# Attention of a pair in four overlapped steps, masks made when needed, in a kernel of windowed attention and two expert mixtures

## What was changed

The order of attention becomes rounds t in which pair t is masked and its minimum taken, pair t-1 goes through exp and scaling, pair t-2 is turned, pair t-3 is weighed, pair t+2 is split and pair t+1 scored. Scores get three buffers in place of two; the turned weights keep two. Each mask is a step of the plan: the first ahead of the first pair, the others in rounds 0, 1 and 2. The embeddings' norms move to the start of the second expert, into another tile. The first four weight pieces are split at every third tick in place of every seventh. The chunks remain three tiles each; the first expert waits for the 12 pairs of its chunk, and each weight piece is waited for where it is used.

```diff
-    SB = 2 if near else 1
+    SB = 3 if near else 1
+    PB = 2 if near else 1
...
-    TURN_LAG, WEIGH_LAG = (1, 2) if near else (0, 0)
-    def attention_order():
...
-                yield ("score", g, p)
...
-            if TURN_LAG <= n < UNITS + TURN_LAG:
-                yield from turn(n - TURN_LAG)
...
-            if near and n < UNITS:
-                yield ("scale", g, p)
-            if n >= WEIGH_LAG:
-                yield from weigh(n - WEIGH_LAG)
...
+    def near_attention():
+
+        yield ("mask", 0)
+        yield ("split_qk", 0, 0, True, True)
+        yield ("score", 0, 0)
+        yield ("split_qk", 0, 1, True, True)
+        for t in range(UNITS + 3):
+            done = max(t - 3, 0) // PAIRS
+            if 1 <= t <= UNITS:
+                yield ("exp", *divmod(t - 1, PAIRS))
+            if t < UNITS:
+                yield ("min", *divmod(t, PAIRS))
+            if 1 <= t <= UNITS:
+                yield ("scale", *divmod(t - 1, PAIRS))
+            if 2 <= t < UNITS + 2:
+                yield from turn(t - 2)
+            yield ("tick", done)
+            if t >= 3:
+                yield from weigh(t - 3)
+                done = (t - 2) // PAIRS
+            yield ("tick", done)
+            if t + 2 < UNITS:
+                yield ("split_qk", *divmod(t + 2, PAIRS), True, True)
+            if t < UNITS and t % PAIRS == 1:
+                yield ("split_v", t // PAIRS)
+            if t < UNITS and t % (NB * PAIRS) == PAIRS + 1:
+                yield ("split_sinks", t // (NB * PAIRS))
+            if t in (0, 1, 2):
+                yield ("mask", t + 1)
+            if t + 1 < UNITS:
+                yield ("score", *divmod(t + 1, PAIRS))
+            yield ("tick", done)
...
+        if u == 0:
+            yield ("prepare",)
+        if near and u == loads[1]:
+            yield ("embeddings",)
...
-    plan = [("embeddings",), ("prepare",)]
...
-        if near and k % 7 == 6 and k // 7 < W1P:
-            plan.append(("split_w", 0, k // 7))
...
+    for k in range(ticks_until(needs(0) if near else G)):
+        go_on_attending()
+        if near and k % 3 == 2 and k // 3 < W1P:
+            plan.append(("split_w", 0, k // 3))
...
-            emb_in = acc[0:EB, max(CHUNKS) - 1, :]
+            emb_in = x1T[0:EB, :, :].rearrange("p k t -> p (k t)")
...
-                        wait_low_w(once, load_of[u], W1P - 1)
-                        once.wait_ge(x_lo, x_parts(FIRST[c + 1] - 1))
+                        once.wait_ge(x_lo, x_parts(needs(u) - 1))
...
+                        wait_low_w(once, load_of[u], k)
```

More of the change, by code:

```diff
@@ L61, in gated_sink_attention_moe_moe @@
     FPP = FT // W2P
+    near = is_near(n_sink, window)
     CHUNKS = [3, 3, 3, 3]
@@ L68, in gated_sink_attention_moe_moe @@
     chunk_of = [c for c in range(NC) for _ in range(CHUNKS[c])]
+    opener = [0 if c % 2 == 0 else EA - 1 for c in range(NC)]
     uses = []
     for c in range(NC):
-        experts = list(range(EA)) if c % 2 == 0 else list(range(EA))[::-1]
-        uses += [(c, e) for e in experts]
+        for e in (range(EA) if c % 2 == 0 else range(EA)[::-1]):
+            parts = [(0, CHUNKS[c])]
+            uses += [(c, e, t, n) for t, n in parts]
     loads = [u for u in range(len(uses)) if u == 0 or uses[u][1] != uses[u - 1][1]]
@@ L75, in gated_sink_attention_moe_moe, with tiles_of_use, cols_of_use, needs @@
     tiles_before = [0]
-    for c, _ in uses:
-        tiles_before.append(tiles_before[-1] + CHUNKS[c])
-    near = is_near(n_sink, window)
+    for use in uses:
+        tiles_before.append(tiles_before[-1] + use[3])
+    def tiles_of_use(u):
+        _, _, t, n = uses[u]
+        return range(t, t + n)
+    def cols_of_use(u):
+        _, _, t, n = uses[u]
+        return slice(t * P, (t + n) * P)
+    def needs(u):
+        c, _, t, n = uses[u]
+        return FIRST[c] + t + n
     KV = 2 if near else NB
@@ L124, in gated_sink_attention_moe_moe @@
     raw_no = {r: n for n, r in enumerate(raws)}
-    TURN_LAG, WEIGH_LAG = (1, 2) if near else (0, 0)
-    def attention_order():
[L131 to L162, removed]
-                yield ("score", g, p)
-                if not near:
-                    yield ("scale", g, p)
-            yield ("tick", max(n - WEIGH_LAG, 0) // PAIRS)
-            if TURN_LAG <= n < UNITS + TURN_LAG:
-                yield from turn(n - TURN_LAG)
-            yield ("tick", max(n - WEIGH_LAG, 0) // PAIRS)
-            if near and n < UNITS:
-                yield ("scale", g, p)
-            if n >= WEIGH_LAG:
-                yield from weigh(n - WEIGH_LAG)
-            yield ("tick", max(n - WEIGH_LAG + 1, 0) // PAIRS)
@@ new lines, in turn, with weigh @@
+    def turn(n):
+        g, p = divmod(n, PAIRS)
+        for r in range(len(rounds_of(g % NB))):
+            yield ("turn", g, p, r)
+        if has_sinks(g) and p % 2:
+            yield ("turn_sinks", g, p // 2)
+    def weigh(n):
+        g, p = divmod(n, PAIRS)
+        for r in range(len(rounds_of(g % NB))):
+            yield ("weigh", g, p, r)
+        if has_sinks(g) and p % 2:
+            yield ("weigh_sinks", g, p // 2)
+        if p % 2:
+            yield ("x_out", g, p // 2)
+    def near_attention():
[29 more added lines that the diff above has]
+            yield ("tick", done)
@@ new lines, in dense_attention @@
+    def dense_attention():
+        for pattern in mask_at:
+            yield ("mask", pattern)
+        for b in range(B):
+            for g in range(b * NB, (b + 1) * NB):
+                for p in range(PAIRS):
+                    yield ("split_qk", g, p, False, True)
+                yield ("split_v", g)
+            for n in range(b * NB * PAIRS, (b + 1) * NB * PAIRS):
+                g, p = divmod(n, PAIRS)
+                yield ("split_qk", g, p, True, False)
+                for kind in ("score", "min", "exp", "scale"):
+                    yield (kind, g, p)
+                yield from turn(n)
+                yield from weigh(n)
+                yield ("tick", (n + 1) // PAIRS)
@@ L176, in mixture_order @@
     def mixture_order(u):
-        c, e = uses[u]
+        c, e, t0, tiles = uses[u]
         last_of_chunk = u + 1 == len(uses) or uses[u + 1][0] != c
@@ L180, in mixture_order @@
         new_next = u + 1 in loads
+        assert not new_next or tiles * FT >= 4 * W1P - 2
+        if u == 0:
+            yield ("prepare",)
+        if near and u == loads[1]:
+            yield ("embeddings",)
         for f in range(FT):
@@ L191, in mixture_order @@
             yield ("tick",)
-        for t in range(CHUNKS[c]):
+        for t in tiles_of_use(u):
             for part in range(FT):
@@ L198, in mixture_order @@
                     yield ("logits_x1", FIRST[c] + t - 1)
-                at = t * FT + part
+                at = (t - t0) * FT + part
                 if new_next and at % 4 == 1 and at // 4 < W1P:
@@ L207, in mixture_order, with ticks_until @@
             yield ("logits_x1", G - 1)
-    plan = [("embeddings",), ("prepare",)]
-    attend = attention_order()
+    plan = [] if near else [("embeddings",)]
+    attend = list(near_attention() if near else dense_attention())
+    attended = [0]
     def go_on_attending():
[L213 to L222, removed]
-        if near and k % 7 == 6 and k // 7 < W1P:
-            plan.append(("split_w", 0, k // 7))
-        k += 1
-    for k in range(min(k // 7, W1P) if near else 0, W1P):
-        plan.append(("split_w", 0, k))
-    for c in range(NC):
-        mixture = [s for u in range(len(uses)) if uses[u][0] == c for s in mixture_order(u)]
+        while attend[attended[0]][0] != "tick":
+            plan.append(attend[attended[0]])
+            attended[0] += 1
+        attended[0] += 1
+    def ticks_until(tiles):
+        ahead = [s[1] for s in attend[attended[0]:] if s[0] == "tick"]
+        return 1 + next(k for k, done in enumerate(ahead) if done >= tiles) if ahead else 0
+    for k in range(ticks_until(needs(0) if near else G)):
+        go_on_attending()
+        if near and k % 3 == 2 and k // 3 < W1P:
+            plan.append(("split_w", 0, k // 3))
+    for k in range(0 if near else W1P):
+        plan.append(("split_w", 0, k))
+    u = 0
+    while u < len(uses):
+        together = [v for v in range(u, len(uses)) if needs(v) == needs(u)]
+        u = together[-1] + 1
+        ahead = ticks_until(needs(u)) if near and u < len(uses) else 0
+        mixture = [s for v in together for s in mixture_order(v)]
         total = sum(s[0] == "tick" for s in mixture)
-        ahead = 3 * PAIRS * CHUNKS[c + 1] if c + 1 < NC else 0
         ticks = given = 0
@@ L240, in gated_sink_attention_moe_moe @@
                 given += 1
-        if c + 2 == NC:
-            while go_on_attending() is not None:
-                pass
+    assert all(s[0] == "tick" for s in attend[attended[0]:])
     plan_no = {s: n for n, s in enumerate(plan)}
@@ L275, in tile_nth @@
     def tile_nth(u, t):
-        return tiles_before[u] + t + 1
```

(70 more changed lines are left out.)

## The program it belongs to

```python
# q, k, v: (2, 8, 768, 64); n_sink 4, window 128
scores = scale * np.matmul(q, k.transpose(0, 1, 3, 2))
keep = is_sink | in_window            # first 4 keys, or one of the last 128
scores = np.where(keep, scores, -1e9)
scores = scores - np.max(scores, axis=-1, keepdims=True)
a = np.exp(scores)
a = a / (np.sum(a, axis=-1, keepdims=True) + 1e-09)
attn_out = np.matmul(a, v)
x = np.ascontiguousarray(attn_out.transpose(0, 2, 1, 3)).reshape(B * S, H * D)   # 1536 x 512

# mixture 1: all 4 experts for every token, F = 1024
p = domain_probs / (domain_probs.sum(-1, keepdims=True) + 1e-09)
for e in range(4):
    out += p[:, e:e + 1] * (np.maximum(x @ w1[e], 0.0) @ w2[e])

# mixture 2 on that: the best of 8 experts by cosine with expert_emb / tau
expert_idx = np.argmax(logits, axis=1)
out[mask] = gate_w[mask, None] * (np.maximum(x[mask] @ w1[e], 0.0) @ w2[e])      # for each e
```

## The kernel as it stood

| | before |
|---|---|
| time, median of 3 runs | 921.7 us (917.49 to 923.97) |
| profiled execution, its own time | 922.45 us |
| span of the profile | 920.7 us |
| mean granted TensorE clock | 0.967 |
| PE busy (share of the span) | 842.8 us (92%) |
| VectorE (DVE) busy | 488.7 us (53%) |
| ScalarE (ACT) busy | 420.1 us (46%) |
| GpSimd (POOL) busy | 187.9 us (20%) |

### One profiled run, no edit

How to read it: one execution, slowest core, us unless ns; L and a number is a source line. 1 busy time by engine, 2 the same in 40 slices (tenths; PEclk the granted TensorE clock), 3 DMA queues, 4 the chain that set the end, 5 groups by cost and what they waited for, 6 DMA issues and landing times. The chain is left out here.

```text
span 920.7 us, 12603 instructions
## 1 busy us (share of the span) xinstructions
PE 842.8 (92%) x4464; PEld 750.7 (82%) x4464; DVE 488.7 (53%) x917; ACT 420.1 (46%) x833; POOL 187.9 (20%) x227
## 2 busy tenths in 40 slices
PE   2467999999999999999999999999992899999995
PEld 2457998989989899898989989989981687788884
DVE  2654666665266666436657523355426455747452
ACT  5565545544355463434546323234223455646351
POOL 6664622121031222112121100000002020121210
PEclk9967999999999999999999999999995899999999
DMA  5331525333033443304343210344204819638250
GB/s 169 115 114 57 170 97 177 111 120 129 35 122 96 149 161 104 103 23 137 107 134 126 83 67 16 119 153 126 81 23 137 286 56 351 236 126 325 63 198 24
DMA packets 48475, 115.72 MB, mean 126 GB/s; under 512 B 4919, under 2 KB 4935, under 8 KB 48400
## 3 DMA queue, kind: packets, MB, share of 16 engines
q1 hardware_dynamic: 44096, 104.25, 34.0%
q0 software_dynamic: 2576, 7.39, 2.4%
q10 hardware_dynamic: 1728, 3.15, 0.9%
HBM read 108.47 MB, written 7.08 MB: 125 GB/s over the span
## 5 line engine op out<-in xcount | busy, mean ns | idle before, releaser
L1243 PE MATMUL bank<-xTh,w1h 128*128 128x384 f32 x512 | 174.0, 340 | 1.5 <-DVE xTl L1031 1.5
L1245 PE MATMUL bank<-xTh,w1l 128*128 128x384 f32 x512 | 171.9, 336 | 0.0
L1244 PE MATMUL bank<-xTl,w1h 128*128 128x384 f32 x512 | 171.9, 336 | 0.0
L1243 PE MATMUL bank<-w2h,hTh 128*128 128x512 f32 x384 | 153.6, 400 | 0.0
L1244 PE MATMUL bank<-w2l,hTh 128*128 128x512 f32 x384 | 150.6, 392 | 0.0
L1245 PE MATMUL bank<-w2h,hTl 128*128 128x512 f32 x384 | 150.5, 392 | 0.0
L840 ACT ACTIVATE hTh<-bank 128x384 fp32r<-128x384 f32 x128 | 62.4, 489 | 143.7 <-PE bank L1245 143.4
L1045 DVE SCALAR_TENSOR_TENSOR hTl<-bank,hTh 128x384 fp32r<-128x384 f32 x128 | 70.8, 555 | 102.4 <-ACT hTh L840 102.0
L677 POOL TENSOR_TENSOR s_sb<-s_sb,expsum 128x520 f32<-128x520 f32 (+2 forms) x48 | 52.3, 1090 | 279.7 <-DVE expsum L1026 279.7
L803 ACT ACTIVATE s_sb<-s_sb,negmax 128x260 f32<-128x260 f32 (+2 forms) x96 | 46.6, 486 | 119.4 <-DVE negmax L1001 119.4
L1243 PEld LDWEIGHTS bank<-xTh,w1h 128*128 128x128 f32 x512 | 96.7, 189 | 2.4 <-issue 1.7
(11 more groups left out here) (184 smaller groups left out, 1462.7 us busy)
## 6 DMA issues: line engine op xcount, KB each, us to landing
ring_a<-w1a SPq DMA_DIRECT2D x52, 512.0 KB, 3.5
ring_a<-w2a SPq DMA_DIRECT2D x52, 512.0 KB, 3.6
ring_b<-w1b SPq DMA_DIRECT2D x32, 512.0 KB, 5.8
ring_b<-w2b SPq DMA_DIRECT2D x32, 512.0 KB, 8.5
raw_qk<-qk SPq DMA_DIRECT2D x48, 256.0 KB, 2.9
raw_v<-v SPq DMA_DIRECT2D x12, 256.0 KB, 3.0
x<-acc ACTq DMA_DIRECT2D x12, 256.0 KB, 2.0
raw_vs<-vsinks SPq DMA_DIRECT2D x2, 192.0 KB, 4.3
```

Source lines behind the costliest of these rows:

```text
L1243: eng.matmul(o, ah, bh, start=start, stop=False)
L1244: eng.matmul(o, ah, bl, start=False, stop=False)
L1245: return eng.matmul(o, al, bh, start=False, stop=stop)
```

## A guess before measuring

The prediction took idle time ahead of the first expert as the bound: 9 us earlier, about 1.5 us back for embeddings, 0.9 us for early scores, about 8 us in sum, giving 913.5 us, range 907 to 920.

## On the chip

The edit saved 0.51% of the run time.

The kernel after takes 917.0 us (median of 9 runs, 914.35 to 917.79); the kernel before, measured beside it, 920.5 us. The measured ratio is 0.9949 with a 95% interval of 0.9935 to 0.9964, so the change is worth 0.5%, or about 4.7 us; the two medians alone differ by 3.5 us.

What follows compares the result with a forecast made beforehand.

Steps and rivals of the forecast that it cites:

- its sum: Whole kernel: 9 us earlier first expert, about 1.5 us back for embeddings, 0.9 us for early scores; about 8 us gained.
- the right stretch: Before the first expert product, which starts at 81.29 us: only idle time there can be won; later TensorE never idles.
- The round: Attention ahead of the first expert: a round comes down from 4.9 to about 3.9 us, work plus remaining engine hops.
- the forecast's bad case: First rounds: crowded GpSimd holds back key loads, rounds stay 4.8 us, expert starts near 81; 924 us; slower given 0.06.
- The start's number: Kernel start: first score gains about 7 us, but GpSimd's 24 us of work puts round 4 near 29 us.
- 72 us: Start of the first expert, after ten rounds at 3.9 us and the last weighing: 9 us earlier than before.
- The embeddings: Ahead of the second expert: TensorE waits for VectorE after the first expert's last product, about 1.5 us back.
- The 0.9 us for scores done early: Ahead of the first expert: two scores more are done early, counted as 0.9 us.

## Review

### Why the forecast held, and why its sum was too large

**The main cause of the gain is the four-step round.** The first expert started at 69.89 us in place of 81.29, and a run that kept the new rounds but put all masks and the embeddings back ahead of the first score started it still earlier, at 67.47 us, and took 0.9897 of the time before. With the old rounds, and masks made when needed, it started at 78.75 us. The run with the old rounds had the four weight pieces (parts of the first expert's weights that GpSimd splits) at their old, later places as well, so the two were not separated; but in all of these kernels the first expert's first product waited last for the attention's result, not for weights. The forecast named the right stretch: TensorE is full from then on but for the embeddings, and only the idle time ahead of the first expert could be won.

**The round was put at 3.9 us; the ten rounds that the forecast counted took 3.60 us on average.** The forecast took about 3.1 us of ScalarE and VectorE work per pair and added 0.8 us for hops between engines, for ten rounds from the score of pair 4 on. The first four took 4.55 us each, while GpSimd was still crowded (busy 9.44 of ten us from 30 to 40), near the 4.8 us of the forecast's bad case. The last six took 2.97 us: from 50 to 60 us ScalarE is busy 9.57 of 10 us and VectorE 9.15, against 6.26 and 6.02 before. With four pairs in flight a round there costs about what its busiest engine works, and little is left of the hops. In the same stretch the granted clock went from 0.60 to 1.00, though TensorE was busy for a little less (6.25 for 6.57 us). The clock did not make the short round, as far as one round can show: from pair 8 to pair 9 the scoring products still took 0.42 us, against 0.28 from 54.94 us on, and that round took 3.00 us, like the others. From the score of pair 14 to the first expert another 5.7 us passed, where the forecast had left about 4. So 72 us came near 69.89 in part by luck: it had the rounds too long and the last step too short.

**The start's number came out, its working only in part.** The forecast said that the 7 us gained at the start would be spent in GpSimd's crowded first rounds, 24 us of work with all four weight pieces, and put pair 4 near 29 us. It was scored at 28.21 us, at 27.04 before the change, and at 28.25 us with all masks made ahead again. But only two of the four weight pieces were split by then; the last ended at 36.28 us. In their place stood a wait that was not in the forecast: ScalarE waited 7.27 us, until 12.85, for the third pair's queries and keys, whose load was issued at 6.68 us, after three weight loads, and GpSimd stood idle for 6.36 us behind it. With the new rounds the early start delayed the first expert by 2.4 us (69.89 against 67.47); with the old ones it brought it forward by 2.5 us (78.75 against 81.29).

**The embeddings were put at 1.5 us; they cost 2.2 us in the changed kernel and more elsewhere.** The embeddings' norms and transposes now stand between the first and the second expert. The wait itself was sized well: 1.59 us behind VectorE, which first empties the last product of the first expert and then scales the embeddings. Transposes of 0.34 us come on top. With the embeddings back ahead of the first score, nothing of the lead went at this place (13.7 us before and behind it). What the sum left out is that TensorE's clock can fall behind such a wait. In a run of the same order of work with only the tiles at other places, the same 1.59 us wait was followed, 1.3 us after the expert's products had begun, by products of 0.52 us in place of 0.33, and 3.8 us of lead went. In the old rounds the wait was 3.92 us, the clock fell to 0.50 and 8.1 us went.

**The 0.9 us for scores done early show at most in part.** One pair more is scored ahead of the first expert. In the run with the tiles at their old places the lead grew from 12.0 us at that expert's start to 12.4 us at its last step.

**The term that was missing is the place of the tiles.** The forecast had no term for it. The third score buffer moved the relu tiles, which are TensorE's weights in an expert's second product, and all tiles behind them by 2080 bytes. Late in the first mixture, where no attention is mixed in, these products came every 233.3 ns in place of 228.75. From the second expert to the end of the first mixture 3.1 us of lead went this way, 3 ns a product in the mean; why it is less there than the late 4.6 ns is open. With the third buffer put behind the other tiles, and nothing else changed, the products were back at 228.75 ns and the kernel took 912.9 us, a ratio of 0.9905. That is near the 8 us that were forecast, but by other terms: 12.4 us won up to the end of the first expert, and 3.8 us lost at the embeddings. With an unused tile of the same size in the kernel before, and no other edit, the products went to 233.3 ns and the ratio was 1.0039. Both directions are shown for the moved tiles as a group, and that it is the relu tiles among them follows by exclusion: in the changed kernel no other engine and no DMA works from 578 to 580 us, and the products still come every 233 ns; of the tiles that TensorE reads in them only the relu tiles were moved. The first products, whose tiles stayed, kept their 340 ns. Which address makes the difference, and whether hTh or hTl alone would do, was not tried.

**The sum.** 11.4 us were won ahead of the first expert (11.3 are left at its last step), 2.2 us lost at the embeddings and 3.1 us in the second products, which leaves 6.0 us at the end of the first mixture; the measured ratio of 0.9949 makes 4.7 us, and the two profiled spans differ by 7.5 us. The stretch behind it differs between single executions of the same instructions by more than this: the kernel before with its tiles moved was 4.5 us behind at the end of the first mixture in the profiled executions, and 0.9 us at the end of their spans.

### What to carry to other kernels

When steps of several items are spread over one round, price the round by the work of its busiest engine in that stretch, GpSimd's extra work of the first rounds included, before adding hops; and don't count on work taken from ahead of the first item if it comes back between the first items on the engine that is short there. Moving a small step into a stretch where TensorE is full costs its wait and perhaps the clock as well, so give it a place where its inputs have long been ready. Before a bigger buffer is judged by the time, see which tiles it moves: put it behind the others, or add an unused tile of the same size to the old kernel, and compare the spacing of the matmuls.

### What the runs showed of the hardware

**The place of the weight tile changes the rate of the products.** With the same instructions, 128x512 products came every 228.75 ns, or every 233.3 ns where their weights lay 2080 bytes further on, also with no other engine and no DMA at work (578 to 580 us of the changed kernel); LDWEIGHTS was shown at 0.19 us in both. The Trainium skill, in "TensorE: Matmul & The Clock Gate", section "Step-by-step: what each phase is for", has loading the next weights take no SBUF bandwidth from the running matmul, by a read port of its own. Here the loads kept their 0.19 us and the products still lost 4.6 ns each, so that sentence does not account for the difference, and no run here shows what does.

**A short wait can halve the clock, or not.** After 1.59 us without a product the expert's next products took 0.34 us in one run and, in another with the same instructions and other tile places, went to 0.52 us 1.3 us after they had begun again. Each is a single execution, and that the tile places have a part in this is not shown. After 3.92 us the granted clock of the next 4 us was 0.50, which is 1.2 GHz.

**A tiny VectorE step can take as long as GpSimd's.** In the changed kernel the 128x2 addition on the sums takes 0.205 us in the median, but 2.18 us when it starts at 30.55 us, 0.19 us after a weight piece of GpSimd that takes 2.34 us; both end at 32.7 us. The Trainium skill, in "SBUF — State Buffer", section "SBUF: two separate sides", says that the two engines share a port pair which one instruction holds to its end, and that on VectorE's side this concerns instructions in a two-port mode or with two inputs from SBUF. These two rows fit the holding; whether this addition is such an instruction, no run here shows.
